# GpSimd's waits without the increment of an unused semaphore behind them

## The edit

The increments of `parts_begun` behind GpSimd's waits are taken out, and with them the semaphore. The waits themselves, their order, the operations and the drains are as before. Two hunks stand for all:

```diff
         def key_high(q, i, place):
             pool.wait_ge(qk_in[i], 32 * (place + 1))
-            pool.sem_inc(parts_begun, 1)
             for h in range(2):
                 pool.wait_ge(k1_in[h], 16 * q)
-                pool.sem_inc(parts_begun, 1)
                 pool.wait_ge(second_in[h], 64 * q)
-                pool.sem_inc(parts_begun, 1)
             high(kh[:, :], kraw[i][:, :]).then_inc(kh_done, 1)
             pool.drain()
 
         def key_low(q, i):
             pool.wait_ge(kh_done, q + 1)
-            pool.sem_inc(parts_begun, 1)
             pool.tensor_tensor(kl[:, :], kraw[i][:, :], f32(kh[:, :]), ALU.subtract).then_inc(kl_done, 1)
             pool.drain()
...
             to, new = partial(pair, h, a), probs(item_of(pair, h, c)[1])
             pool.wait_ge(probs_ready, scored(*item_of(pair, h, c + (0 if second else 1))))
-            pool.sem_inc(parts_begun, 1)
             if second:
                 pool.wait_ge(added, ADDED[pair, h, a, 0])
-                pool.sem_inc(parts_begun, 1)
                 pool.tensor_tensor(to[:, :], to[:, :], new[:, :], ALU.add).then_inc(added, 1)
             else:
                 if pair > 0 and h != a:
                     pool.wait_ge(sums_ready, 2 * pair)
-                    pool.sem_inc(parts_begun, 1)
                 pool.tensor_tensor(to[:, :], new[:, :], probs(item_of(pair, h, c + 1)[1])[:, :], ALU.add).then_inc(added, 1)
             pool.drain()
```

More of the change, by code:

```diff
@@ L271, in build @@
     spread_ready = sem("spread_ready"); q_zeroed = sem("q_zeroed")
-    loads_begun = sem("loads_begun"); parts_begun = sem("parts_begun")
+    loads_begun = sem("loads_begun");
     parts_pool = sem("parts_pool"); parts_act = sem("parts_act");
```

## The program it belongs to

```python
def _attn_ref(q, k, v, centroids):          # q, k, v: (2, 8, 768, 64); 16 centroids per head
    ...
    q_assign = np.argmax(np.einsum('bhsd,hcd->bhsc', q_n, c_n), axis=-1)
    k_assign = np.argmax(np.einsum('bhsd,hcd->bhsc', k_n, c_n), axis=-1)
    mask = q_assign[:, :, :, None] == k_assign[:, :, None, :]
    scores = np.where(mask, scale * np.matmul(q, k.transpose(0, 1, 3, 2)), -1000000000.0)
    attn = np.exp(scores - np.max(scores, axis=-1, keepdims=True))
    attn = attn / (np.sum(attn, axis=-1, keepdims=True) + 1e-09)
    return np.matmul(attn, v)
...
# feed-forward, w_k: 512 x 1024
x = sigmoid(xr @ w_r) * (np.maximum(xk @ w_k, 0.0) ** 2 @ w_v)
# mixer
u = x + (np.maximum(x.T @ w_tok1, 0.0) @ w_tok2).T
out = u + np.maximum(u @ w_ch1, 0.0) @ w_ch2
```

## Where the time went without the edit

| quantity | value |
|---|---|
| time, median of 3 runs | 687.33 us (685.95 to 688.28) |
| profiled execution, time / span | 685.14 us / 683.3 us |
| TensorE busy | 645.1 us (94%) |
| VectorE busy | 377.9 us (55%) |
| ScalarE busy | 294.9 us (43%) |
| GpSimd busy | 281.5 us (41%), 172 instructions |
| chain that ended last | PE 72%, POOLq 9%, DVE 7%, issue 3% |
| share of POOLq L741 in the chain from 0 to 290 us | 13.4% |
| TensorE's waits for GpSimd's query masks (L682), 140 to 250 us | 4.6 us, two waits, the longest 3.4 us |

### One profiled run, no edit

One profiled execution on the slowest core, in us unless ns is written; L12 is line 12 of the kernel. 1 busy time (PEld: TensorE's weight loads), 2 busy tenths in 40 slices (PEclk: granted clock), 3 DMA queues, 4 the chain that ended last, 5 costly groups with the idle time before them and its releaser, 6 DMA issues.

```text
span 683.3 us, 10309 instructions
## 1 busy us (share of the span) xinstructions
PE 645.1 (94%) x3779; PEld 542.8 (79%) x3779; DVE 377.9 (55%) x697; ACT 294.9 (43%) x554; POOL 281.5 (41%) x172
## 2 busy tenths in 40 slices
PE   6789999999889999989999999999899999999998
PEld 2445566666456644889999999998799999999998
DVE  4965777877676684464562534416357378244040
ACT  3555665666466676462451614424121333033030
POOL 6656587878788860000000000499343594000000
PEclk9799999999999999999999999999999999999999
DMA  7352636647454420100300000340000020000010
GB/s 234 97 135 59 151 86 159 169 105 177 111 122 123 110 85 24 32 32 0 115 0 0 0 0 1 139 139 0 1 1 1 0 93 1 24 36 23 35 36 35
DMA packets 33550, 46.02 MB, mean 67 GB/s; under 512 B 16352, under 2 KB 21216, under 8 KB 33504
## 3 DMA queue, kind: packets, MB, share of 16 engines
q1 hardware_dynamic: 33504, 45.43, 24.6%
HBM read 22.61 MB, written 3.15 MB: 38 GB/s over the span
## 4 chain that ended last, share of the span: by engine, by line
PE 72%; POOLq 9%; DVE 7%; issue 3%; ACT 3%; POOL 2%; DMA 2%; SPq 0%; DVEq 0%; ACTq 0%
PE ps_x L1350 7%; PE ps_x L1352 7%; PE ps_x L1351 7%; PE ps_v L1222 6%; PE ps_s L1350 6%; PE ps_s L1352 6%; PE ps_s L1351 6%; POOLq L741 6%; PE ps_v L1352 5%; PE ps_v L1351 5%; PE ps_v L1350 5%; PE ps_s L1208 3%; PE ps_x L1184 3%; PE ps_s L1209 2%; DVE halfmax L1581 2%
## 5 line engine op out<-in xcount | busy, mean ns | idle before, releaser
L1581 DVE TENSOR_REDUCE halfmax<-ps_x 128x1 f32<-128x384 f32 x186 | 100.2, 553 | 50.1 <-PE ps_x L1184 49.0
L889 ACT ACTIVATE probs<-ps_s 128x384 f32<-128x384 f32 x160 | 73.3, 490 | 30.0 <-PE ps_s L1209 23.1
L1208 PE MATMUL ps_s<-q,k 128*128 128x384 f32 x192 | 74.4, 388 | 3.2 <-ACT probs L889 2.5
L1222 PE MATMUL ps_v<-probs,vt 128*64 128x384 f32 x320 | 76.2, 504 | 0.0
L1184 PE MATMUL ps_x<-k,q 128*128 128x384 f32 (+1 forms) x186 | 68.3, 370 | 8.0 <-POOL q L682 4.6
L618 POOL TENSOR_SCALAR t1h<-stage 128x1536 fp32r<-128x1536 f32 x1 | 1.5, 1476 | 179.2 <-PE ps_x L1352 179.2
L1209 PE MATMUL ps_s<-q,k 128*128 128x384 f32 (+1 forms) x192 | 65.6, 342 | 0.0
L740 POOL TENSOR_TENSOR acc<-probs 128x768 f32<-128x768 f32 x28 | 51.3, 1831 | 18.7 <-ACT probs L889 7.8
L1208 PEld LDWEIGHTS ps_s<-q,k 128*128 128x128 f32 x192 | 36.8, 192 | 27.4 <-issue 19.5
L1184 PEld LDWEIGHTS ps_x<-k,q 128*128 128x128 f32 (+1 forms) x186 | 36.5, 196 | 16.4 <-issue 9.0
L1834 DVE TENSOR_TENSOR xt<-xt,ps_x 128x384 f32<-128x384 f32 x16 | 8.9, 554 | 68.4 <-PE ps_x L1352 68.4
(11 more groups left out here) (344 smaller groups left out, 1756.3 us busy)
## 6 DMA issues: line engine op xcount, KB each, us to landing
k<-kh SPq DMA_DIRECT2D x28, 192.0 KB, 3.2
q<-qh SPq DMA_DIRECT2D x28, 192.0 KB, 3.4
qraw<-in_q_t SPq DMA_DIRECT2D x8, 384.0 KB, 3.3
kraw<-in_k_t SPq DMA_DIRECT2D x8, 384.0 KB, 4.3
vt<-in_v SPq DMA_DIRECT2D x16, 192.0 KB, 3.9
stage<-in_w_ch SPq DMA_DIRECT2D x4, 768.0 KB, 5.6
out_t<-xt SPq DMA_DIRECT2D x16, 192.0 KB, 1.9
k<-kl SPq DMA_DIRECT2D x14, 192.0 KB, 4.0
```

Source lines behind the costliest of these rows:

```text
L889: act.activation(probs(n)[:, cols], ps_s[:, (2 * ORDER[p, n] + half) % 3, 0:HALF], ACT.Exp, scale=SCALE).then_inc(probs_ready, 1)
L1208: pe.matmul(dst, k2[i][h][:, keys], q2[i][h][:, q], start=True, stop=False)
L1222: mm = pe.matmul(ps_v[h * D:(h + 1) * D, half, 0:HALF], vt[pair % 2][h][:, c, :], probs(n)[:, half * HALF:(half + 1) * HALF], start=(c == ...
L1581: dve.tensor_reduce(halfmax[:, n // 2, n % 2:n % 2 + 1], rough_bank(q, n), AX.X, ALU.max).then_inc(halfmax_ready, 1)
```

## Forecast, written ahead of the run

TensorE was taken to bound the kernel nearly everywhere, but GpSimd the chain from about 142 to 231 us; 45 shorter gaps there, 1.6 to 4.4 us, taken as 2.6 us off the end, gave 684.7 us, range 681 to 688 us.

## Timing with the edit

Slower: a run takes 1.7% more time than it did.

The changed kernel takes 698.14 us (median of 6 runs, 696.56 to 701.22) against 686.64 us for the kernel before (6 runs beside it). The ratio is 1.0172, with a 95% interval of 1.0149 to 1.0195: the change makes the kernel slower by 1.7%, some 11.5 us. The profiled execution took 701.22 us, the longest of the six, so its differences are somewhat larger than those of the medians.

The account below looks back on a forecast made before the run.

Parts of the forecast that it names:

- What GpSimd saves in its gaps: 45 GpSimd gaps between 142 and 231 us: shorter waits save 1.6 to 4.4 us, taken as 2.6 us.
- the middle that it speaks of: The 2.6 us saving taken between 1.6 us and 4.4 us for the 45 gaps.
- its own prices: GpSimd gap behind a drain: 0.26 us with one wait, 0.35 two, 0.65 five; new form 0.22 us.
- the upper end: All waits ride on the operations, the 45 gaps shrink to 0.22 us, saving 4.4 us in sum.
- Time taken from GpSimd's gaps in this stretch comes off the end.: From about 142 to 231 us the chain of waits runs through GpSimd, so gap savings shorten the kernel; 2.6 us taken.
- The strongest way to the other side: Faster GpSimd meets more DMA traffic and VectorE work; early pairs grow some 0.3 us each, kernel 689.5 us.
- 0.13 for slower: Chance given to the whole kernel becoming slower by over 0.3%; 0.52 faster by over 0.3%, 0.35 within 0.3%.

## Review

### Why the prediction was wrong

The prediction was 684.7 us, some 2 us faster; measured were 698.14 us, against 686.64 us for the kernel before.

**The main cause.** GpSimd's shorter gaps moved its operations against VectorE's: in an early pair it came to the add of the next probabilities 14.26 us behind its first add of the pair, 15.28 us in the kernel before. The divisions of the attention output, VectorE operations with two SBUF operands, came to start some 0.1 us behind the start of a GpSimd add, and stood until that add was over. In two later pairs they stood until the operation behind it, a 3.5 us subtraction that makes the low part of a weight, was over as well. Their mean rose from 0.92 to 1.80 us, and where weights are cut, two of them took 5.84 us instead of 1.02 us. TensorE waits for what stands behind them in VectorE's queue, the queries in preparation (`qraw`): these waits rose from 4.2 to 14.1 us. This was shown by runs: with the divisions alone replaced by reductions of the same tile, which were not held up (0.54 us each), the changed kernel took 682.0 us; with the waits left as the change puts them and GpSimd delayed by some 0.75 us at one place in every pair from the second on, it took 682.25 us.

**The sum of the loss.** The span grew by 16.1 us in the profiled executions (683.3 to 699.4 us). TensorE's idle time grew from 38.2 to 47.6 us (span less busy time), 9.4 us of it. Its busy time grew from 645.1 to 651.8 us, the other 6.7 us, for the same 3,779 matmuls: behind the long waits it ran at a lower granted clock for a while, at 0.50 for 5.1 us behind a wait of 4.97 us, and its mean granted clock fell from 0.985 to 0.976. So such a wait cost more than its own length.

**What GpSimd saves in its gaps: right in kind, too small.** The prediction gave 1.6 to 4.4 us for the 45 gaps between 142 and 231 us, and took 2.6 us; the middle that it speaks of is 3.0 us, and by its own prices the upper end is rather 4.5 to 5 us. Neither slip decides the outcome. By the gaps after (0.16 us with one wait, 0.22 us with two, about 0.26 us with three and 0.35 us with five, against 0.26, 0.35, 0.46 and 0.65 us) it is 20 x 0.10 + 20 x 0.13 + 3 x 0.20 + 2 x 0.30, an estimate of some 5.8 us. How much of it comes off the end is not shown by itself. GpSimd's share of the chain that ended last fell from 9% to 2%, but that is no measure of a saving: VectorE had taken its place, and with GpSimd delayed, where the loss is gone, the share is 9% again. In that kernel, 0.9947 of the kernel before, the gain sits in one later pair (34.77 to 30.04 us), in which the divisions also take 1.02 us instead of 2.66 us.

**The step that failed: "Time taken from GpSimd's gaps in this stretch comes off the end."** In the sum it took GpSimd as an engine that only waits and is waited for. In these traces GpSimd's operations also hold up VectorE's operations with two SBUF operands, and which of them are hit depends on when each begins, to within some tenths of a microsecond. VectorE's product with the rank of the clusters, ahead of the divisions in its queue, shows how narrow it was. In the kernel before it began 0.25 us ahead of the end of one GpSimd operation and slipped into the gap behind it (0.66 us). In the changed kernel it began 0.3 to 0.6 us into the next add and took 1.7 to 2.0 us. By itself this is not the loss: with only the divisions replaced the kernel took 682.0 us, with the product still at 1.63 us. An early pair of heads was 1.0 us longer there than in the kernel before (29.32 and 28.30 us), which fits the product's longer wait, but no run isolates that. But it made VectorE's queue late by 1 us, enough to put the divisions behind the start of the next add. With the product replaced by a reduction, the changed kernel took 683.3 us; the same replacement in the kernel before gave 683.73 us, 0.9985 of its base (0.9957 to 1.0012), no gain that can be told from none. In two early pairs another operation with two SBUF operands, the comparison that forms the one-hot clusters, was then held up in its stead (2.16 us), and the divisions met the add all the same (2.63 us a couple): the product is one way into the collision, not the only one.

**The strongest way to the other side: in part the right mechanism, mis-sized.** The prediction named a faster GpSimd that meets more of the DMA traffic and of VectorE's work, and gave it, from no row, 0.3 us for each early pair and 689.5 us in all. The runs show VectorE's part; none looks at the DMA traffic. Measured was 3.5 us for an early pair (28.40 to 31.94 us), and up to 5 us for one with a weight to cut (31.50 to 36.44 us). What was missing is that VectorE's operation does not share but stands still for a whole GpSimd operation, that TensorE waits behind it, and that the clock falls behind the wait. The kernel before had shown what one collision costs: two divisions at 197.53 us took 2.66 us there, beside a GpSimd add from 197.86 to 199.77 us, where others took 1.02 us.

Of the first of these the Trainium skill states in "SBUF — State Buffer", section "Who interferes with whom": "A DVE instruction with two SBUF inputs contends with a GpSimd instruction that reads SBUF, not with one that only writes it", and that the one that begins later stands until the first is done. The traces agree on each part: the divisions, begun 0.1 us behind an add, stood beside adds and weight subtractions (up to 5.85 us a couple), not beside the memset (1.02 us), and neither the product with one operand in PSUM (0.54 us) nor the reductions (0.54 us) were held up.

**Chances.** 0.13 for slower looks low for a change that shifts one engine by 1 us in each pair, when the trace of the kernel before already showed two couples of divisions held up (2.66 and 2.21 us). One outcome does not show what the chance should have been.

### What to carry to other kernels

Before gaps on GpSimd are shortened, lay its timeline beside VectorE's, and mark VectorE's operations with two SBUF operands that have something behind them for which TensorE waits: their place against GpSimd's operations is part of the schedule. Here a shift of 1 us in each pair cost 11.5 us, against gaps that were shorter by some 5.8 us. Where the profile shows one form of operation with two durations (0.55 and up to 2.19 us a division in the kernel before), ask whether the longer one holds a wait that is counted as busy time; here it did. If such a shift costs, look for the collision first: here a delay of 0.75 us at one place gave back the 1.7%, and the kernel ended at 0.9947 of the kernel before.

### What the runs showed of the hardware

- In the pairs, one wait at a GpSimd operation behind a drain added nothing to the gap (0.16 us, against 0.17 us for a drain without any); in the first operations the gap with one wait was 0.22 us. A second wait added 0.06 us in the pairs, and ten bare increments took 0.75 us.
- Of two divisions in a row on VectorE, the first waited out a GpSimd add of 1.82 us and the second the subtraction of 3.54 us behind it: 5.84 us for the two, where two others took 1.02 us.
- A wait of 1.78 us of TensorE's, in the changed kernel up to 147.87 us, was followed by a granted clock of 0.73 on average over the next 5.9 us.
